# A reordered opening: pooled attention taken earlier, its outputs in two parts, and its spread written first in PSUM

### What does this kernel compute?

```python
def sm_attn(qq, kk, vv):                       # softmax with max subtracted, eps 1e-9
    s = scale * np.matmul(qq, kk.transpose(0, 1, 3, 2))
    a = np.exp(s - np.max(s, axis=-1, keepdims=True))
    return np.matmul(a / (np.sum(a, axis=-1, keepdims=True) + 1e-09), vv)

q_d, k_d, v_d = (t.reshape(B, H, S // 4, 4, D).mean(axis=3) for t in (q, k, v))
out_up = np.repeat(sm_attn(q_d, k_d, v_d), 4, axis=2)      # each pooled row for 4 tokens
mask = np.abs(pos[:, None] - pos[None, :]) < 4             # the local part: a band of 7
out_local = masked_softmax(scale * q @ k.T, mask) @ v      # same max and eps
x = (out_up + out_local).transpose(0, 2, 1, 3).reshape(B * S, H * D)   # 2304 x 512
x = (np.maximum(x @ moe_w_in, 0) ** 2) @ moe_w_out                     # 512 -> 2048 -> 512
h = np.maximum(np.maximum(x @ w1, x @ w2), x @ w3)                     # 512 -> 768
out = h @ w_out                                                        # 768 -> 512
```

### What does the change do?

TensorE takes the pooled scores ahead of the local scores of block 1, and the pooled transposes ahead of the local scores of block 2, whose mask product is put ahead of those transposes. `pooled_outputs` is split: the products with the first half of the pooled v begin once three additions to `vd` are done, and those with the second half once all six are. `add_pooled` opens the accumulation in the `first` tiles, with 4 matmuls of 288 columns where there were 8 of 96 and 192, and all three `block_outputs` add to it. ScalarE takes the pooled exps ahead of those of blocks 1 and 2, and VectorE makes the copies of the pooled transposes in place of ScalarE. The normalisation of the pooled outputs is one product per head group. Some PSUM banks, one later place and the counts of `IDLE` (68 transposes before, 60 after) are changed to fit.

```diff
@@ -84,15 +84,15 @@
 
     FIRSTS = [("first", c) for c in range(KC)]
     opening = [(kind, c) for c in range(KC) for kind in ("qT", "kT")] + [("kE",)]
-    opening += pair("S", 0) + [("kP",)] + pair("S", 1) + pair("ps", 0) + pair("ps", 1) + pair("S", 2) + pair("P", 0)
-    opening += pair("pt", 0) + pair("pt", 1) + [("po", 0), ("po", 1)] + pair("P", 1) + [("block", 0), ("add", 0, 1), ("add", 1, 1)]
-    opening += [("block", 1)] + pair("P", 2) + [("add", 2, 2), ("add", 3, 2), ("block", 2)]
+    opening += pair("S", 0) + [("kP",)] + pair("ps", 0) + pair("ps", 1) + pair("S", 1) + [("mask", 2)] + pair("pt", 0) + pair("pt", 1)
+    opening += pair("S", 2) + pair("P", 0) + [("begin", 0), ("begin", 1), ("po", 0), ("po", 1)] + pair("P", 1)
+    opening += [("add", 2), ("add", 3), ("add", 0), ("add", 1), ("block", 0), ("block", 1)] + pair("P", 2) + [("block", 2)]
     BANK_OF = {("kE",): 4, ("kP",): 5, ("po", 0): 2, ("po", 1): 3}
-    for kind, pairs in {"S": (6, 0, 6), "P": (0, 0, 0), "ps": (2, 4), "pt": (2, 4)}.items():
+    for kind, pairs in {"S": (6, 0, 6), "P": (4, 0, 6), "ps": (2, 4), "pt": (2, 4)}.items():
         for n, bk in enumerate(pairs):
             BANK_OF.update({(kind, n, e): bk + e for e in range(2)})
     for c, bk in enumerate((4, 6, 0, 2)):
-        BANK_OF.update({("qT", c): bk, ("kT", c): bk + 1, ("first", c): 4 + c})
+        BANK_OF.update({("qT", c): bk, ("kT", c): bk + 1, ("first", c): (0, 1, 4, 5)[c]})
     for c in range(KC):
         BANK_OF.update({("qF", c): c % 2, ("kF", c): c % 2})
     for a in (2, 3):
@@ -102,8 +102,8 @@
         BANK_OF[("out", i)] = i % 2
         BANK_OF.update({(kind, i, e): e for kind in ("S", "P") for e in range(2)})
 
-    IDLE = {("qT", 0): 20, ("qT", 2): 6, ("kT", 2): 6, ("S", 0, 0): 6, ("S", 2, 0): 3, ("P", 0, 0): 7, ("pt", 0, 0): 3,
-            ("pt", 1, 0): 3, ("po", 0): 12, ("P", 1, 0): 2}
+    IDLE = {("qT", 0): 20, ("qT", 2): 6, ("kT", 2): 6, ("S", 0, 0): 6, ("pt", 0, 0): 3, ("pt", 1, 0): 2, ("P", 0, 0): 3, ("po", 0): 3,
+            ("po", 1): 9, ("P", 1, 0): 2}
 
     heads = []
     for c in range(KC):
@@ -121,7 +121,7 @@
 
     SECOND_AT = [((0, 0, 0), ("qF", 0)), ((0, 0, 0), ("qF", 1)), ((0, 0, 3), ("qF", 2)), ((0, 1, 0), ("qF", 3)),
                  ((0, 1, 2), ("kF", 0)), ((0, 1, 3), ("kF", 1)), ((0, 2, 0), ("kF", 2)), ((0, 2, 1), ("kF", 3)),
-                 ((0, 2, 3), ("S", 3)), ((0, 3, 3), ("ps", 2)), ((0, 4, 3), ("P", 3)), ((0, 5, 0), ("pt", 2)),
+                 ((0, 2, 3), ("S", 3)), ((0, 4, 0), ("ps", 2)), ((0, 4, 3), ("P", 3)), ((0, 5, 0), ("pt", 2)),
                  ((0, 5, 1), ("S", 4)), ((0, 6, 2), ("ps", 3)), ((0, 7, 2), ("P", 4)), ((0, 7, 3), ("pt", 3)),
                  ((0, 8, 0), ("S", 5)), ((0, 9, 0), ("po", 2)), ((0, 9, 0), ("po", 3)), ((0, 10, 3), ("P", 5)),
                  ((0, 11, 1), ("out", 3)), ((0, 11, 2), ("out", 4)), ((0, 12, 0), ("out", 5))]
@@ -885,9 +884,9 @@
                 full(last, ("kP",))
 
 
-            def block_scores(i):
+            def block_masks(i):
                 ps = [bank(task) for task in pair("S", i)]
-                half, at = i // BL, QR * (i % BL)
+                half = i // BL
                 if i == 0:
                     pe.wait_ge(unseen_copied, 2)
                 elif i == BL:
@@ -897,6 +896,12 @@
                 for e in range(2):
                     mm(view(ps[e][:QR, :KC * KR], "p (c k) -> p c k", c=KC), ones_r,
                        mask_r[:, which].unsqueeze(1).broadcast_to([QR, KC, KR]), start=True, stop=False)
+
+            def block_scores(i):
+                if i != BL - 1:
+                    block_masks(i)
+                ps = [PS[:, ATT[bank_of(0, task)]] for task in pair("S", i)]
+                half, at = i // BL, QR * (i % BL)
                 if i % BL == 0:
                     for c in range(KC):
                         for kind in (("qT", "kT"), ("qF", "kF"))[half]:
@@ -941,43 +946,47 @@
                                                    pooled_probs(a, e)[:, i, SB * kn:SB * (kn + 1)], ident[:SB, :SB])
                 full(last, ("pt", a, e))
 
-            def pooled_outputs(a):
+            def pooled_outputs_begun(a):
                 ps = bank(("po", a))
-                pe.wait_ge(vd_made, 6)
+                pe.wait_ge(vd_made, 3)
                 for e in range(2):
                     read(pe, 0, ("pt", a, e))
+                pooled_products(ps, a, 0)
+
+            def pooled_outputs(a):
+                ps = PS[:, ATT[bank_of(0, ("po", a))]]
+                pe.wait_ge(vd_made, 6)
+                full(pooled_products(ps, a, 1), ("po", a))
+
+            def pooled_products(ps, a, kn):
                 for n in range(KC):
                     h, i, e, at = KC * (a % 2) + n, n // 2, n % 2, (D + 1) * n
-                    for kn in range(2):
-                        last = mm(ps[:SB, at:at + D + 1], pooled_probsT(a, e)[:, SB * (2 * i + kn):SB * (2 * i + kn + 1)], vd[:, kn, h, :],
-                                  start=kn == 0, stop=kn == 1)
-                full(last, ("po", a))
+                    last = mm(ps[:SB, at:at + D + 1], pooled_probsT(a, e)[:, SB * (2 * i + kn):SB * (2 * i + kn + 1)], vd[:, kn, h, :],
+                              start=kn == n == 0, stop=kn == 1 and n == KC - 1)
+                return last
 
 
             def block_outputs(i):
+                ps = [PS[:, ATT[bank_of(0, task)]] for task in FIRSTS]
                 if i == 0:
-                    ps = [bank(task) for task in FIRSTS]
                     pe.wait_ge(v_blk_loaded, 16 * BL)
-                else:
-                    ps = [PS[:, ATT[bank_of(0, task)]] for task in FIRSTS]
                 for e in range(2):
                     read(pe, 0, ("P", i, e))
                 for c in range(KC):
                     for e in range(2):
                         last = mm(ps[c][64 * e:64 * e + 64, QR * i:QR * (i + 1)], v_blk[:, i, 2 * c + e], probsT(i, e, c)[:KR],
-                                  start=i == 0, stop=i == BL - 1)
+                                  start=False, stop=i == BL - 1)
                     if i == BL - 1:
                         full(last, FIRSTS[c])
                 if i < BL - 1:
                     last.then_inc(outputs_made, 1)
 
-            def add_pooled(c, blocks):
+            def add_pooled(c):
+                ps = bank(FIRSTS[c])
+                read(pe, 0, ("po", c // 2))
                 if c == 0:
-                    pe.wait_ge(od_first_made, 1)
                     pe.wait_ge(spread_made, 3)
-
-                for tokens in (slice(0, QR * blocks), slice(QR * blocks, HT)):
-                    mm(PS[:, ATT[bank_of(0, ("first", c))], tokens], od_first[:, P * c:P * (c + 1)], spread[:, tokens], start=False, stop=False)
+                mm(ps[:, :HT], od_first[:, P * c:P * (c + 1)], spread, start=True, stop=False)
 
 
             def block_out(i):
@@ -1169,6 +1183,8 @@
                     block_probs(*at)
                 elif kind == "pt":
                     pooled_turn(*at)
+                elif kind == "begin":
+                    pooled_outputs_begun(*at)
                 elif kind == "po":
                     pooled_outputs(*at)
                 elif kind == "block":
@@ -1391,10 +1407,6 @@
                     act.wait_ge(outputs_made, 1)
                 free(A(all_probsT(i, e), view(ps[:KR, :KC * QR], "p (c q) -> p c q", c=KC), ACT.Copy), ("P", i, e))
 
-            def pooled_turned(a, e):
-                ps = bank(("pt", a, e))
-                free(A(pooled_probsT(a, e), ps[:SB, :2 * SD], ACT.Copy), ("pt", a, e))
-
             def second_x(i):
                 ps = bank(("out", i))
                 A(xs(1, HI, QR * (i - BL), QR * (i - BL + 1)), view(ps[:, :KC * QR], "p (c q) -> p c q", c=KC), ACT.Copy).then_inc(second_hi, 1)
@@ -1427,20 +1439,19 @@
             for c in range(KC):
                 q_features("qT", c)
             scale_sums(0)
-            for i in range(2):
-                for e in range(2):
-                    block_exps(i, e)
+            for e in range(2):
+                block_exps(0, e)
             for a in range(2):
                 for e in range(2):
                     pooled_exps(a, e)
-            for a in range(2):
+            for i in (1, 2):
                 for e in range(2):
-                    pooled_turned(a, e)
-            for e in range(2):
-                block_exps(2, e)
+                    block_exps(i, e)
+            for i in W_FIRST[:1]:
+                split_w(i)
             for e in range(2):
                 block_turned(1, e)
-            for i in W_FIRST[:2]:
+            for i in W_FIRST[1:2]:
                 split_w(i)
             block_turned(2, 0)
             copy_unseen(1)
@@ -1749,8 +1760,8 @@
                 link(V.tensor_scalar(rec, o[:, :, :, D], EPS, float(POOL), ALU.add, ALU.mult))
                 link(V.reciprocal(rec, rec))
                 dst = view(od_first, "p (a c d) -> p a c d", a=2, c=KC)
```

(21 more changed lines are left out.)

### Where does the old version spend its time?

One profiled execution on the slowest core, in us unless ns is written; L12 is line 12 of the kernel. 1 busy time (PEld: TensorE's weight loads), 2 busy tenths in 40 slices (PEclk: granted clock), 3 DMA queues, 4 the chain that ended last, 5 costly groups with the idle time before them and its releaser, 6 DMA issues.

```text
span 786.1 us, 14024 instructions
## 1 busy us (share of the span) xinstructions
PE 774.6 (99%) x5553; PEld 747.9 (95%) x5553; DVE 549.9 (70%) x703; ACT 356.2 (45%) x965; POOL 277.9 (35%) x248
## 2 busy tenths in 40 slices
PE   8999999999999999999999999999999999999997
PEld 7899999999999999999999999999999999899996
DVE  4446998999998989889880058656676564854562
ACT  4576785464674455654453567552124110511113
POOL 5457852446942447743362422545000000000000
PEclk9689999999999999999999999999999999999999
DMA  8991510140510245101000222240022000220002
GB/s 166 273 265 48 128 36 31 32 94 8 131 31 2 61 100 119 36 9 52 11 31 2 81 84 83 81 137 1 2 81 81 1 1 20 82 60 2 1 1 80
DMA packets 53256, 49.95 MB, mean 64 GB/s; under 512 B 23520, under 2 KB 44800, under 8 KB 52424
## 3 DMA queue, kind: packets, MB, share of 16 engines
q1 hardware_dynamic: 50756, 48.47, 23.3%
q10 hardware_dynamic: 2436, 0.60, 0.4%
HBM read 37.70 MB, written 11.21 MB: 62 GB/s over the span
## 4 chain that ended last, share of the span: by engine, by line
PE 90%; POOL 3%; DMA 2%; DVE 1%; ACT 1%; issue 1%; SPq 1%; ACTq 0%; POOLq 0%; DVEq 0%
PE PS L786 27%; PE PS L788 26%; PE PS L787 26%; PE PS L1033 2%; PE PS L828 2%; DMA v_tok<-v 1%; DMA out<-late 1%; PE PS L811 1%; POOL G L2203 1%; PE PS L819 1%; POOL vd L2148 1%; PE PS L835 1%; PE PS L980 1%; PE PS L918 1%; PE PS L967 1%
## 5 line engine op out<-in xcount | busy, mean ns | idle before, releaser
L2203 POOL TENSOR_TENSOR G<-g,G 128x288 fp32r<-128x288 f32 x128 | 145.4, 1137 | 219.2 <-ACT G L1303 219.1
L786 PE MATMUL PS<-G,WO 128*128 128x288 f32 x512 | 155.2, 303 | 0.6 <-ACT x2s L1310 0.3
L787 PE MATMUL PS<-G,WO 128*128 128x288 f32 x512 | 151.2, 295 | 0.0
L788 PE MATMUL PS<-G,WO 128*128 128x288 f32 x512 | 150.9, 295 | 0.0
L786 PE MATMUL PS<-XS,WI 128*128 128x288 f32 x480 | 146.1, 304 | 0.0
L787 PE MATMUL PS<-XS,WI 128*128 128x288 f32 x480 | 141.7, 295 | 0.0
L788 PE MATMUL PS<-XS,WI 128*128 128x288 f32 x480 | 141.5, 295 | 0.0
L1298 ACT ACTIVATE PS<-PS 128x288 f32<-128x288 f32 x128 | 50.8, 397 | 129.0 <-PE PS L788 113.4
L786 PEld LDWEIGHTS PS<-G,WO 128*128 128x128 f32 x512 | 96.2, 188 | 3.1 <-issue 1.2
L787 PEld LDWEIGHTS PS<-G,WO 128*128 128x128 f32 x512 | 96.9, 189 | 0.0
L788 PEld LDWEIGHTS PS<-G,WO 128*128 128x128 f32 x512 | 96.7, 189 | 0.0
(11 more groups left out here) (236 smaller groups left out, 1592.1 us busy)
## 6 DMA issues: line engine op xcount, KB each, us to landing
x_scratch<-x2s SPq DMA_DIRECT2D x8, 576.0 KB, 5.5
late<-x_scratch SPq DMA_DIRECT2D x12, 384.0 KB, 3.9
out<-late SPq DMA_DIRECT2D x15, 256.0 KB
qk<-q SPq DMA_DIRECT2D x6, 576.0 KB, 5.5
qk<-k SPq DMA_DIRECT2D x3, 1152.0 KB, 9.4
vb<-v SPq DMA_DIRECT2D x3, 1152.0 KB, 7.6
WOr<-moe_w_out SPq DMA_DIRECT2D x6, 512.0 KB, 7.4
WIr<-moe_w SPq DMA_DIRECT2D x19, 128.0 KB, 2.4
```

The source lines that it names most:

```text
L786: mm(dst, wt(HI), xt_(HI), start=first, stop=False, skip_group_check=onto)
L787: mm(dst, wt(HI), xt_(LO), start=False, stop=False, skip_group_check=onto)
L788: return mm(dst, wt(LO), xt_(HI), start=False, stop=last, skip_group_check=onto)
L2203: Q.tensor_tensor(G[:, s % NGR, LO], g32[:, s % 2], G[:, s % NGR, HI].bitcast(f32), ALU.subtract).then_inc(g_ready, 1)
```

### How fast was the old version?

| what | value |
|---|---|
| time, median of 3 runs | 780.53 us (779.69 to 782.52) |
| the profiled execution's own time | 787.87 us |
| its span | 786.1 us |
| TensorE (PE) busy | 774.6 us, 99% |
| VectorE (DVE) busy | 549.9 us, 70% |
| ScalarE (ACT) busy | 356.2 us, 45% |
| GpSimd (POOL) busy | 277.9 us, 35% |
| granted clock, 40 slices of the span, in tenths | 9689999... (9 in all that follow) |

### What did the forecast say?

It took TensorE to set the opening's end, waiting for the pooled v from GpSimd. Savings of 1.1 + 0.4 = 1.5 us gave 779.0 us, range 773.5 to 782.5 us.

### What happened to the run time?

Run time stayed within half a per cent, up by 0.49%.

The changed kernel takes 784.61 us (median of 6, 782.41 to 786.27), where the kernel before takes 780.32 us (median of 6). The ratio of their executions is 1.0049 (the two medians alone give 1.0055), with a 95% interval of 1.0032 to 1.0066: slower by 0.3 to 0.7%. The profiled executions say the opposite, 785.55 us after and 787.87 before, and the clock is why: the profiled execution of before had a mean granted clock of 0.988, while the 46 executions of before timed beside the later experiments show 0.998 to 1.000. The six of the changed kernel show 0.993 to 0.999.

What follows compares the result with a forecast made beforehand.

Steps and rivals of the forecast that it cites:

- The step that failed: Opening: TensorE waits for the pooled v; pooled scores, exps and transposes go earlier but were not what the products waited for.
- The slower way it named: Opening: VectorE's added copies delay block 0's transposes, TensorE idles near 21 us, clock falls: 7 us lost, 787 us; chance 0.11.
- The clock of the kernel before: Profiled opening: half clock from 27.6 to about 43.7 us loses 8 us of work; timed executions may well not have it.
- Half of the products of the pooled outputs off the wait, 1.1 us: Opening, after GpSimd's last addition: half of the 32 products, 2.29 us in all, leave the wait, saving about 1.1 us.
- Blocks 0 and 1 behind the spread, counted as nothing: Opening, after the pooled outputs: overlap with the normalisation is lost, but that ends about 1 us earlier; counted as nothing.
- Four spread matmuls for eight, 0.2 to 0.5 us: Opening's spread: four matmuls do the same 1152 columns as eight, saving 0.2 to 0.5 us for the starts alone.

### Why was the prediction wrong?

It forecast 779.0 us, 1.5 us less than before, in a range of 773.5 to 782.5 us; the change made the kernel 0.49% slower, 784.61 us, outside the range. That the change stayed within 0.5%, to which it gave 0.65, is luck: it meant a small gain.

**The main cause.** TensorE's order puts the transposes of block 0's probabilities ahead of the pooled outputs, and in the changed kernel these transposes wait for VectorE. VectorE's normalisation of block 0 now comes behind the minima of both pooled scores and of block 1 and ends at 21.57 us (19.95 us before). The four copies of pooled transposes, new on VectorE and out of the very PSUM banks that block 0's transposes want, come behind that. TensorE stands idle for 2.27 us (0.29 us before), and then the granted clock falls to 0.50 for some 6.8 us. The loss lies in the opening: in the traces the first product of the MLP starts at 38.10 us in the changed kernel and at 33.26 us in an execution of the kernel before without a fall, and from there to the end the two take 745.7 and 746.9 us.

With the copies back on ScalarE and that normalisation taken earlier, and TensorE's order untouched, the kernel took 779.91 us against 779.95 of before (ratio 1.0002): the loss is gone. With the copies and the normalisation left late, and the idle time filled with useless transposes, the clock held and the kernel took 781.77 us (ratio 1.0020). So of the 0.49%, roughly 0.29% (2.3 us) was the clock and 0.20% (1.6 us) the lateness. One execution of the changed kernel fits this: at a mean clock of 0.999 it took 782.41 us.

**The step that failed.** The prediction said that TensorE waits for the pooled v, and that the earlier pooled work is not what the products wait for. That was true of the kernel before, and it was carried over to the changed one without asking what each task of the new order waits for; its sum has no term for a wait for VectorE. The pooled v was ready at 23.84 us, but the products that want its second half came behind 28.2 us: the path had gone over to VectorE, with a wait of 2.27 us and the fall of the clock behind it. A walk along VectorE's new list with durations of the old trace would have shown it: minima of block 1 1.0 us, normalisation of block 0 2.4 us, four copies 1.4 us (on ScalarE then), in a row, between block 1's scores and block 0's transposes.

**The slower way it named.** VectorE's copies hold back block 0's transposes, TensorE stands idle near 21 us, the clock falls: this is what happened, with the late normalisation as the other half of the wait. It was given 0.11, for slower by over 0.5%, and priced at 7 us for the clock alone. The six executions of the changed kernel lost 2 to 6 us in all: the fastest took 782.41 us at a mean clock of 0.999, the slowest 786.27 us at 0.995.

**The clock of the kernel before.** The guess that its timed executions have no fall was right: 46 of them show 0.998 to 1.000. The fall in its profiled execution was priced at 8 us of lost work; that execution took 787.87 us, 6.0 us more than a profiled one without a fall (781.87 us) and 7.6 us more than the median of the timed ones (780.32 us). The prediction put the start of that fall at 27.6 us; a mean clock of 0.80 from 26 to 28 us puts it at 27.2 us, which changes nothing in what it concluded.

**Half of the products of the pooled outputs off the wait, 1.1 us.** The size was right once the wait for VectorE was removed. With the copies on ScalarE and the early normalisation, the time from GpSimd's last addition to the last pooled output was 1.31 us (24.02 to 25.33), and 2.33 us before (24.31 to 26.64), 1.02 us less.

**Blocks 0 and 1 behind the spread, counted as nothing.** This term was mis-sized. In the kernel before, from the end of block 1's transposes to the first MLP product took 5.73 us without a gap (27.53 to 33.26). With the new order and no wait for VectorE ahead of block 0's transposes it took 6.67 us (26.25 to 32.92), although the spread itself was shorter: there is a wait of 0.50 us for the normalisation of the pooled outputs, which block 0 used to cover, and one of 0.74 us for the copies of block 2's transposes, which two spread products used to cover. That gives back 0.94 of the 1.02 us, and next to nothing is left for even the repaired kernel to win. That the old order would keep the gain was not shown: with the spread put back behind the local outputs, block 0 waited 0.68 us for PSUM banks that the change had given to block 1's transposes.

**Four spread matmuls for eight, 0.2 to 0.5 us.** At full clock 2.39 us (1.29 + 1.10) became 2.18 us, 0.2 us less: the low end.

### What carries over to other kernels?

When a task is moved ahead in one engine's order, walk the lists of the engines that feed it: what was moved pushes back everything behind it there, and a PSUM bank given to a new owner adds a wait that no list shows. A term that shortens one wait is worth nothing if another wait has come to stand last. Compare the mean clock of the timed executions before trusting a profiled one: here the profile of the faster kernel was the longer of the two.

### What did the runs show of the hardware?

Executions of one and the same kernel differed in whether the clock fell. With the copies on ScalarE, the early normalisation and the spread behind the local outputs, the kernel had six executions at a mean clock of 0.998 or 0.999 and six at 0.988 to 0.990, and in the changed kernel with the spread put back alone an idle time of 1.44 us near 21 us went by without a fall in the one execution that was traced. What decides it stays open. With twelve unit transposes and one repeated mask product in the idle time of the changed kernel the clock stayed up in all of eleven executions, which was worth roughly 2.3 us.

VectorE's work slowed beside GpSimd's. In the changed kernel the normalisation of block 0 ran while GpSimd was adding up the pooled v, and that of block 1 while GpSimd stood idle (start us, us, engine, line, operation):

```profile
18.52 0.96 DVE L1741 TENSOR_SCALAR prs<-prs 96x8 f32<-96x8 f32 x1
...
19.76 1.81 DVE L1743 TENSOR_TENSOR WIr<-WIr,prs 96x832 f32<-96x832 f32 x1
...
25.41 0.16 DVE L1741 TENSOR_SCALAR prs<-prs 96x8 f32<-96x8 f32 x1
...
25.84 1.02 DVE L1743 TENSOR_TENSOR WIr<-WIr,prs 96x832 f32<-96x832 f32 x1
```

The same two instructions took 2.77 us in the first case and 1.18 us in the second, a difference of 1.6 us on the way to block 0's transposes. In the kernel before they took 2.17 us for block 0 (0.33 + 1.84), so 0.6 us of it came with the change. The 0.96 us end at 19.48 us, and GpSimd's addition of that moment ends at 19.46 us. In the changed kernel with the spread put back alone, the same instruction ended at 18.37 us, just where GpSimd went from one addition to the next, and took 0.16 us; there TensorE waited 1.44 us ahead of block 0's transposes and not 2.27. So most of the difference between these two waits is the moment at which VectorE and GpSimd met.

The Trainium skill, page "SBUF — State Buffer", section "Who interferes with whom", says that VectorE and GpSimd share one pair of SBUF ports, and that where both want it, the one that issues first has it for its whole instruction. The trace agrees in that the first instruction's 0.96 us is mostly not its own 0.16 us and ends with GpSimd's addition, but no run here took GpSimd's additions away.
